# Attention output on one Trainium2 core: one fold matmul group for two heads, the halves of the value product added by GpSimd, and the hash in a head's first slot

**Profiler page.** One profiled execution on the slowest core, in us unless ns is written; L12 is line 12 of the kernel. 1 busy time (PEld: TensorE's weight loads), 2 busy tenths in 40 slices (PEclk: granted clock), 3 DMA queues, 4 the chain that ended last, 5 costly groups with the idle time before them and its releaser, 6 DMA issues.

```text
span 715.5 us, 13064 instructions
## 1 busy us (share of the span) xinstructions
PE 703.4 (98%) x4028; PEld 600.6 (84%) x4028; DVE 558.3 (78%) x897; ACT 489.0 (68%) x920; POOL 327.5 (46%) x300
## 2 busy tenths in 40 slices
PE   7999999999999999999999999999999999999996
PEld 4999999999999688888888888888888888888884
DVE  8999999999997787179972353798888788888884
ACT  7888887888887748289963453766656665676663
POOL 7887797788642520000000000364555655466453
PEclk9999999999999999999999999999999999999998
DMA  4215412133062479079970000232322533334221
GB/s 138 73 42 177 166 40 61 39 109 94 24 238 105 127 237 320 0 244 353 346 291 0 0 0 28 76 103 92 113 89 88 165 99 88 95 119 139 88 82 64
DMA packets 40530, 85.05 MB, mean 119 GB/s; under 512 B 5584, under 2 KB 9840, under 8 KB 40496
## 3 DMA queue, kind: packets, MB, share of 16 engines
q1 hardware_dynamic: 37776, 77.01, 32.4%
q0 software_dynamic: 2000, 6.98, 3.0%
q10 hardware_dynamic: 720, 0.64, 0.3%
HBM read 76.82 MB, written 6.68 MB: 117 GB/s over the span
## 4 chain that ended last, share of the span: by engine, by line
PE 95%; DVE 1%; POOL 1%; issue 1%; ACT 1%; DMA 1%; POOLq 0%; DVEq 0%; ACTq 0%
PE psA L1735 18%; PE psA L1629 12%; PE psA L1435 10%; PE ps L1465 9%; PE psA L1441 8%; PE psA L1759 6%; PE psA L1760 6%; PE psA L1763 6%; PE ps L1650 4%; PE ps L1651 4%; PE ps L1656 4%; PE ps L1476 3%; PE psA L1562 2%; PE ps L1409 1%; PE ps L1441 1%
## 5 line engine op out<-in xcount | busy, mean ns | idle before, releaser
L611 POOL TENSOR_TENSOR hres<-hexp,hres 128x512 f32<-128x512 f32 x46 | 60.0, 1305 | 295.8 <-DVE hres L1361 199.1
L683 ACT ACTIVATE pTh<-psA 128x384 fp32r<-128x384 f32 x192 | 83.8, 490 | 33.2 <-PE psA L1441 31.9
L978 DVE TENSOR_TENSOR pTl<-psA,pTh 128x384 fp32r<-128x384 f32 x192 | 97.9, 551 | 10.3 <-ACT pTh L683 8.8
L971 DVE TENSOR_SCALAR_CACHE_REDUCE psA<-psA 128x768 f32<-128x768 f32 x96 | 91.8, 956 | 1.3 <-PE psA L1435 1.2
L1435 PE MATMUL psA<-K,Q 128*128 128x384 f32 x384 | 89.7, 356 | 2.4 <-ACT probs L667 1.6
L667 ACT ACTIVATE probs<-psA,negmax 128x768 f32<-128x768 f32 x96 | 87.4, 910 | 0.1
L889 ACT ACTIVATE habs<-psA 128x512 f32<-128x512 f32 x48 | 28.7, 598 | 82.0 <-PE psA L1735 81.9
L1257 DVE TENSOR_TENSOR wil<-rawi,wih 128x512 fp32r<-128x512 f32 x48 | 78.2, 1632 | 0.0
L1241 DVE SCALAR_TENSOR_TENSOR hTl<-psA,hTh 128x512 fp32r<-128x512 f32 x32 | 21.9, 685 | 66.0 <-ACT hTh L788 66.0
L614 POOL TENSOR_TENSOR hsum<-hsum,hres 128x512 f32<-128x512 f32 x46 | 69.5, 1511 | 8.2 <-POOL hres L611 8.2
L1759 PE MATMUL psA<-woh,sh 128*128 128x512 f32 x180 | 70.0, 389 | 0.0
(11 more groups left out here) (260 smaller groups left out, 1688.6 us busy)
## 6 DMA issues: line engine op xcount, KB each, us to landing
w2s<-in_moe_w SPq DMA_DIRECT2D x9, 2048.0 KB, 8.8
w1s<-in_moe_w SPq DMA_DIRECT2D x9, 2048.0 KB, 8.2
rawi<-in_moe_w_in SPq DMA_DIRECT2D x48, 256.0 KB, 2.7
rawo<-in_moe_w_out SPq DMA_DIRECT2D x48, 256.0 KB, 2.8
raw<-in_qk SPq DMA_DIRECT2D x16, 384.0 KB, 3.0
vs<-in_v SPq DMA_DIRECT2D x16, 192.0 KB, 2.4
x_rows<-X SPq DMA_DIRECT2D x1, 1728.0 KB, 6.5
x_rows<-X SPq DMA_DIRECT2D x1, 1512.0 KB, 5.5
```

Source lines behind the costliest of these rows:

```text
L683: nc.scalar.activation(pTh[u // TPGR % 2][:, g * TPH:(g + 1) * TPH, u % TPGR * P:(u % TPGR + 1) * P], turn_ps(s)[:, g, 0:HALF].rearrange(" ...
L971: V.tensor_scalar(psA[u % 2][:, :, 0:HALF], psA[u % 2][:, :, 0:HALF], PENALTY, PENALTY, ALU.min, ALU.min, accum_out=negmax[:, u % 4:u % 4 ...
L978: V.tensor_tensor(pTl[u // TPGR % 2][:, g * TPH:(g + 1) * TPH, cols], turn_ps(s)[:, g, 0:HALF].rearrange("p (t n) -> p t n", t=TPH), pTh[u ...
```

**Starting point.**

| what | value |
|---|---|
| time, median of 3 runs | 717.47 us (716.77 to 717.57) |
| profiled execution: time, span | 717.43 us, 715.5 us |
| granted TensorE clock, mean | 0.997 of full |
| TensorE matmuls busy over the span | 703.4 us (98%) |
| VectorE busy | 558.3 us (78%) |
| ScalarE busy | 489.0 us (68%) |
| GpSimd busy | 327.5 us (46%) |
| chain that ended last | PE 95%, DVE 1%, POOL 1%, issue 1%, ACT 1%, DMA 1% |

**Computes.**

```python
def _attn_ref(q, k, v, proj):            # q, k, v: (2, 8, 768, 64), proj: (64, 6)
    scale = 1.0 / np.sqrt(D)
    q_bits = (np.einsum('bhsd,dk->bhsk', q, proj) > 0)
    k_bits = (np.einsum('bhsd,dk->bhsk', k, proj) > 0)
    powers = 2 ** np.arange(6)
    mask = np.sum(q_bits * powers, -1)[..., :, None] == np.sum(k_bits * powers, -1)[..., None, :]
    scores = scale * np.matmul(q, k.transpose(0, 1, 3, 2))
    scores = np.where(mask, scores, -1000000000.0)
    attn = np.exp(scores - np.max(scores, axis=-1, keepdims=True))
    attn = attn / (np.sum(attn, axis=-1, keepdims=True) + 1e-09)
    return np.matmul(attn, v)

def reference(**kwargs):
    attn_out = _attn_ref(...)
    x = attn_out.transpose(0, 2, 1, 3).reshape(B * S, H * D)      # 1536 x 512
    x = _moe_ref(x, ...)    # gate x @ w_gate + bias, best of 8 experts, relu MLP 512-1024-512
    return _moe2_ref(x, ...)                                      # softplus MLP 512-2048-512
```

**Patch.** In the kernel after, ScalarE copies a value product in two instructions, so that both halves lie in partitions 0 to 63 (`oT`, 64 x 2 x 384), and GpSimd adds them (`add_halves`) into `oT2`, the even head in partitions 0 to 63 and the odd head in 64 to 127. One fold of three matmuls (`fold_pair`) then serves the same 384 rows of two heads, with 144 columns, through a `foldg` with zeros where the other head's rows are, and one multiplication (`normalise_pair`) writes both heads. The last two heads (four groups) keep the fold of before. The twelve matmuls of a value product are spread over its slots as 2 (the end of the group before), 6 and 4 instead of 4, 4 and 4, and the 2 stand ahead of the slot's scores. The query is no longer scaled by GpSimd; VectorE's row maximum multiplies by the scale in place of a second minimum. The hash moves from a head's third slot to its first, and the fold of a pair stands in the fourth slot of each head.

```diff
 PAIRS = HEADS * TPB // TPGR
 SUMS = 4 * TPGR
 CONSTS = 4
+SINGLE = PAIRS - 4
+FOLDS = SINGLE // 2
+XPAIR = 2 * XROW
 MOE_BYTES = 139264
...
         probs_bits = [work(f"probs_bits{i}", [P, S], 67584 + 3072 * i, F32R) for i in range(2)]
         raw = [work(f"raw{i}", [P, S], 73728 + 3072 * i) for i in range(2)]
         vs = [work(f"vs{i}", [P, TPB, D], 79872 + 1536 * i) for i in range(2)]
-        oT = [work(f"oT{i}", [P, COLS], 82944 + 1536 * i) for i in range(2)]
+        oT = [work(f"oT{i}", [P, 2, COLS], 82944 + 4608 * i) for i in range(2)]
+        oT_end = [work(f"oT_end{i}", [P, COLS], 82944 + 4608 * i) for i in range(2)]
+        oT2 = [work(f"oT2_{i}", [P, COLS], 90624 + 1536 * i) for i in range(2)]
         bits = [work(f"bits{i}", [P, SHARE], 86016 + 768 * i) for i in range(2)]
         foldg = work("foldg", [P, HEADS * XROW], 93696)
         hashc = work("hashc", [P, STRIP + ROWS + 4], 98304)
...
         outv = out.rearrange("(n p) d -> n p d", p=P)
         BODIES = HEADS // 2
+
+        def hash_slots(j):
+
+            if type(j) is int and j in (0, BODIES - 2):
+                return (2 if j == 0 else 0, TPB + 2)
+            return () if type(j) is int and j == BODIES - 1 else (0, TPB)
+
+        def taken(G):
+
+            return 2 * G + 2 if type(G) is not int or G < SINGLE else SINGLE + G + 1
+
+        def folded(G):
+
+            return G - SINGLE + FOLDS + 1
         dv = sem("dv")
         bias_step, lg_step, above_ready, within_ready, lane_ready, pick_ready, gates_ready = map(
...
                 pool.wait_ge(signal, value)
                 pool.sem_inc(pool_waits, 1)
-            def scale(i, par):
-
-                wait_reg(raw_in[par], (i // 2 + 1) * 16 if type(i) is int else (i - par) * 8 + 16)
-                pool.tensor_scalar(qs[par][0:D, :], raw[par][0:D, :], -SCALE, None, ALU.mult).then_inc(scaled, 1)
-
             def split_first():
                 wait_reg(consts, 13)
                 wait_reg(raw_in[0], 16)
                 pool.tensor_copy(K1[0][0:D, :], raw[0][D:P, :]).then_inc(q_split, 1)
                 wait_reg(q_split, 1)
-                wait_reg(first_scaled, 1)
-                pool.tensor_copy(Q2[0][0:D, :], qs[0][0:D, :]).then_inc(q_split, 1)
+                pool.tensor_copy(Q2[0][0:D, :], raw[0][0:D, :]).then_inc(q_split, 1)
                 wait_reg(q_split, 2)
                 pool.sem_inc(q_split, 1)
                 wait_reg(zeroed, 4)
...
                                    ALU.subtract).then_inc(v_split, 1)
             split_first()
-            scale(1, 1)
             split_v(0, 0)
+
+            def add_halves(i, par, t):
+
+                wait_reg((k_split, v_split)[t], i + 1)
+                wait_reg(oT_ready, taken(i * 2 - 4 + t))
+                if par == 0 and not (type(i) is int and i == 2):
+                    wait_reg(out_done, i - 3 + t)
+                pool.tensor_tensor(oT2[t][par * D:(par + 1) * D, :], oT[t][0:D, 0, :], oT[t][0:D, 1, :], ALU.add).then_inc(summed, 1)
+                wait_reg(summed, i * 2 - 3 + t)
             def prepare(i, par):
                 split_qk(i, par)
-                scale(i + 1, 1 - par)
+                if not (type(i) is int and i < 2):
+                    add_halves(i, par, 0)
                 split_v(i, par)
+                if not (type(i) is int and i < 2):
+                    add_halves(i, par, 1)
             prepare(1, 1)
             prepare(2, 0)
...
             def take_oT(G, par):
                 act.wait_ge(pv_done, G + 1)
-                if not (type(G) is int and G < 2):
-                    act.wait_ge(out_done, G - 1)
-                nc.scalar.activation(oT[par][:, :], last_ps if type(G) is int and G == PAIRS - 1 else ps6[:, 0:COLS],
+                if not (type(G) is int and G >= SINGLE):
+                    if not (type(G) is int and G < 2):
+                        act.wait_ge(summed, G - 1)
+                    for x in range(2):
+                        nc.scalar.activation(oT[par][0:D, x, :], ps6[x * D:(x + 1) * D, 0:COLS], ACT.Copy).then_inc(oT_ready, 1)
+                    return
+                if G < SINGLE + 2:
+                    act.wait_ge(summed, G - 1)
+                else:
+                    act.wait_ge(out_done, folded(G - 2))
+                nc.scalar.activation(oT_end[par][:, :], last_ps if type(G) is int and G == PAIRS - 1 else ps6[:, 0:COLS],
                                      ACT.Copy).then_inc(oT_ready, 1)
             def body(j, first=False, last=False):
...
             def row_max(s, u):
                 dve.wait_ge(scores_done, s + 1)
-                V.tensor_scalar(psA[u % 2][:, :, 0:HALF], psA[u % 2][:, :, 0:HALF], PENALTY, PENALTY, ALU.min, ALU.min,
+                V.tensor_scalar(psA[u % 2][:, :, 0:HALF], psA[u % 2][:, :, 0:HALF], -SCALE, PENALTY, ALU.mult, ALU.min,
                                 accum_out=negmax[:, u % 4:u % 4 + 1]).then_inc(max_done, 1)
             def low_pT(s, u, g):
...
             def normalise(G, gm, col, b):
                 n = b * TPB + gm % 2 * TPGR
-                head = G // 2 if type(G) is int else (G - gm) // 2 + gm // 2
+                head = G // 2
+                of = slice(head % 2 * TPB, (head % 2 + 1) * TPB)
                 if gm % 2 == 0:
                     dve.wait_ge(den_ready, head + 1)
-                    V.reciprocal(inv[:, :], den[:, :]).then_inc(inv_ready, 1)
-                    dve.wait_ge(inv_ready, head + 1)
-                dve.wait_ge(out_done, G + 1)
+                    V.reciprocal(inv[:, of], den[:, of]).then_inc(inv_ready, 1)
+                    dve.wait_ge(inv_ready, head - HEADS + BODIES + 2)
+                dve.wait_ge(out_done, folded(G))
                 V.tensor_tensor(X[:, n:n + TPGR, bass.ds(col, XROW)],
                                 ps7[:, 0:TPGR * XROW].rearrange("p (t d) -> p t d", d=XROW),
-                                inv[:, gm % 2 * TPGR:(gm % 2 + 1) * TPGR].unsqueeze(2).broadcast_to([P, TPGR, XROW]), ALU.mult
+                                inv[:, of][:, gm % 2 * TPGR:(gm % 2 + 1) * TPGR].unsqueeze(2).broadcast_to([P, TPGR, XROW]), ALU.mult
                                 ).then_inc(x_ready, 1)
+
+            def normalise_pair(q, t, b):
+
+                if t == 0:
+                    dve.wait_ge(den_ready, q * 2 + 2)
+                    V.reciprocal(inv[:, :], den[:, :]).then_inc(inv_ready, 1)
+                    dve.wait_ge(inv_ready, q + 1)
+                dve.wait_ge(out_done, q * 2 + t + 1)
+                n = b * TPB + t * TPGR
+                V.tensor_tensor(X.rearrange("p t (h d) -> p t h d", d=XROW)[:, n:n + TPGR, bass.ds(q * 2 - b * H, 2), :],
+                                ps7[:, 0:TPGR * XPAIR].rearrange("p (t h d) -> p t h d", h=2, d=XROW),
+                                inv.rearrange("p (h g t) -> p g t h", h=2, g=2)[:, t, :, :].unsqueeze(3).broadcast_to([P, TPGR, 2, XROW]),
+                                ALU.mult).then_inc(x_ready, 1)
             def body(j, b, first=False, last=False):
                 for u in range(2 * TPB):
...
                     par = (u // TPB + 1) % 2
                     if not (last and u >= 2 * TPB - 2):
                         row_max(s + 2, u + 2)
-                    if u % TPB == 2 and not last:
+                    if u in hash_slots(j):
                         take_bits(i + 2, 1 - par)
                     if type(j) is int and j == BODIES - 2:
                         choose(u)
                     if last:
                         collect(u)
-                    if u % TPGR == 1 and not (first and u < 7):
-                        back = (u - 7) // TPB
-                        at = j * 2 + back
-                        of = at // H if type(at) is int else b
-                        normalise(j * 4 + (u - 7) // TPGR, (u - 7) // TPGR % 4, at * XROW - of * H * XROW, of)
+                    if last and u in (2, 5):
+                        normalise_pair(j - 1, u // TPGR, b)
+                    elif u % TPB == TPGR and not first and not last:
+                        normalise_pair(j - 1, u // TPB, (j - 1) * 2 // H if type(j) is int else b)
+                    if last and u in (7, 10):
+                        normalise(SINGLE + u // TPGR - 2, u // TPGR - 2, (HEADS - 2 - b * H) * XROW, b)
                     low_pT(s, u, 0)
                     low_pT(s, u, 1)
...
             for x in (Q2, K2):
                 for par in range(2):
                     V.memset(x[par][D:P, :].bitcast(F32), 0.0).then_inc(zeroed, 1)
-            dve.wait_ge(raw_in[0], 16)
-            V.tensor_scalar(qs[0][0:D, :], raw[0][0:D, :], -SCALE, None, ALU.mult).then_inc(first_scaled, 1)
             take_bits(0, 0)
             dve.wait_ge(z0k_done, 1)
             V.tensor_scalar(bits[1][:, :], ps6[:, 0:SHARE], bound_k, worth_k, ALU.is_ge, ALU.mult).then_inc(bits0k_ready, 1)
             dve.wait_ge(k_high, 1)
```

(95 more changed lines are left out.)

23 lines of the change are left out of this document (11 added, 12 removed).

**After the run.** The kernel now needs 1.0% more time.

The kernel after takes 724.07 us (723.33 to 726.43), the kernel before 717.43 us: ratio 1.010, 95% interval 1.0075 to 1.0125. The forecast was 713.3 us, 710.3 to 717.5.

What follows compares the result with a forecast made beforehand. It took TensorE to bound the attention slots, with VectorE and ScalarE close behind. 717.5 - 5.3 (folds) + 1.5 (unevenness) - 0.4 (start) = 713.3 us, range 710.3 to 717.5 us.

Steps and rivals of the forecast that it cites:

- the one that judged GpSimd: GpSimd in attention: loses the scaling, 2.13 us a head, gains two additions of about 1 us; no limit.
- The slow case: Each head: copies ahead of ScalarE's high parts, fold waiting for GpSimd's addition; 7 us of waits, 719.2 us; slower: 0.12.
- TensorE's saving: Attention folds on TensorE: 28 of 0.59 us become 14 of 0.80 us, 5.3 us less.
- The unevenness: Attention slots: hash slot light on TensorE, six-value slot the reverse, about one slot of buffering; 1.5 us lost.
- The start: Start of the kernel: the query no longer waits for its scaling, about 0.4 us gained.

**Why the prediction was wrong.**

The main cause: GpSimd is late, and TensorE waits for it. With the same arithmetic on every engine, but GpSimd's waits in another order and its one-time work moved behind an addition, the kernel took 715.05 us instead of 724.07. These 9.0 us turn a gain of 2.0 us (0.9974 of before, interval 0.9964 to 0.9984) into a loss of 6.6 us.

The step that failed is the one that judged GpSimd: it loses the scaling of 2.13 us a head, gains two additions of about 1 us, and so "it is no limit". The sum had no term for waits on it, and the runs show three, of 2.39, 0.47 and 2.83 us. Counting the work that comes and goes was the wrong measure, and so is the busy share, which is 46% before and 45% after. There are three reasons.

- **Hand-offs count.** In before a head takes GpSimd 13.71 us (114.59 to 128.30 in its timeline), of which it waits 2.22 us for TensorE: 11.49 us of its own. Less 2.13, plus two additions of 1.0, is 11.4 us. But the measured head is 12.98 us, because the program has semaphore waits on both sides of each addition: four gaps of 0.36, 0.52, 0.34 and 0.49 us. That is nearly as long as TensorE's new head of 13.07 us. The Trainium skill, "GPSIMD Engine Reference", section "Instruction dispatch", asks for a wait on the producer's semaphore between dependent GpSimd instructions, since consecutive ones are no barrier between its cores. The trace here shows the price, 0.18 us for one such wait and up to 0.52 us where several stand in a row. Putting the long-met waits first, so that they overlap the running operation, brought the time to 718.29 us.
- **The deadline moved.** Before, TensorE wanted only GpSimd's splits, and in steady heads these of q and k ended 4.4 to 4.6 us ahead of the scores that need them; a needless copy of 0.8 us in every head cost 0.7 us in all. Now the fold on TensorE wants the addition in a fixed slot, and the addition stands directly behind 7.6 us of splits. The same needless copy costs 5.9 us.
- **One-time work has nowhere to go.** The gate bias (2.3 us) and the first logits (3.0 us) stood ahead of the splits of an odd head, whose addition is the next one wanted. With 0.09 us of slack a head, that delay ends in waits of 2.39 and 2.83 us at the folds. Moving just this work gave 716.64 us. Putting the fold two slots later instead gave only 721.74 us, because a late GpSimd also holds the next head's scores.

The slow case that the prediction named had the doubled copies on ScalarE and a fold that waits for GpSimd's addition, cost 7 us of waits, gave 719.2 us, and got a chance of 0.12. Its second half was the right mechanism. It speaks of 0.5 us a head more than TensorE gains, but its sum sets the 7 us against the gain; by its words it would have given 724.5 us. That this is near the measured time is luck, for the waits were three and not one in each head. Its first half, the doubled copies, costs nothing in the steady heads: with one copy of each product left out they are as long as with both, within 0.03 us a body.

The other terms, read from the kernel of 715.05 us, in which GpSimd is not late. A body is two heads, eight make up attention, and bodies 1 to 5 are the steady ones:

- TensorE's saving was put at 5.3 us, 28 folds of 0.59 us becoming 14 of 0.80; that is 0.76 us for each of the seven bodies with a pair's folds. A pair's fold takes 0.64 us. A steady body gained 1.12 us, five of them 5.6 us, and the last two bodies gained nothing: the total is near the forecast because the two errors offset each other.
- The unevenness was put at 1.5 us over all. In the steady bodies no loss shows: with the value matmuls spread evenly they take 26.30 us instead of 26.12. The first body and the last two lose 3.2 us (0.67, 0.64 and 1.88). Leaving out a copy on ScalarE returns 2.6 us there; spreading the values evenly there returns 0.2 us in the first body and nothing in the last two together.
- The start was put at 0.4 us gained. The first scores of body 0 start between 11.03 and 11.87 us in runs with the same start, against 11.30 before: no gain is shown.
- Together 717.1 - 5.6 + 3.2 = 714.7 us, against 715.05 measured. Without the lateness the time would have been within the forecast's range, but with half of its gain: 2.0 us instead of 4.2.

The parts of the change are not worth their sum. In before, the values spread as 6, 4 and 2 alone cost 9.8 us, and the hash in the first slot alone nothing; in the kernel of 715.05 us, taking the hash back to the third slot costs 5.2 us. That slots of nearly equal work for TensorE are the reason fits these times, but it is argued and not shown: the even spread of the values in the kernel of 715.05 us took 715.37 us, the same within the noise. The unscaled query was not tried alone. Why bodies 6 and 7 lose as much as they do, beyond the share of the copies, stays open; the length of body 6 also moves by 0.8 us between kernels whose folds don't wait in it (27.57 us with GpSimd's waits reordered, 28.36 with the one-time work moved as well).

**What to carry to other kernels.**

When work moves to an engine with a low busy share, follow its own chain through one period, gaps between dependent instructions included, and compare that with the period of the engine that sets the pace; then look for the slot in which the result is wanted and for one-time work ahead of it. Put waits that are surely met ahead of the wait for the operation still running, and one-time work right behind the last thing that somebody waits for. The load of a slot is a property of all its parts: trying one part of a schedule change alone can show a loss, 9.8 us here, that the whole does not have.

**What the runs showed of the hardware.**

TensorE's granted clock after a wait. Stretches of the kernel after, around its two long waits, and then one of the kernel with the pair's first fold two slots later:

```profile
96.00:100.00 4.00, 1.61 (x11) 1.29 (x10) 2.17 (x7) 2.22 (x6) 2.81 (x3) 1.00 0.34 91
100.00:104.00 4.00, 4.00 (x31) 3.97 (x31) 3.16 (x7) 2.87 (x8) 2.98 (x5) 1.00 0.21 62
...
154.00:156.00 2.00, 0.57 (x4) 0.57 (x5) 0.00 (x0) 0.00 (x0) 1.28 (x2) 1.00 0.52 101
156.00:158.00 2.00, 2.00 (x13) 2.00 (x12) 1.25 (x3) 1.16 (x3) 1.48 (x3) 0.57 0.24 95
158.00:160.00 2.00, 2.00 (x8) 2.00 (x8) 1.41 (x3) 0.59 (x2) 1.50 (x3) 0.58 0.76 235
```
```profile
154.00:158.00 4.00, 3.78 (x16) 3.69 (x16) 1.03 (x3) 0.23 (x3) 2.71 (x4) 0.57 0.35 98
```

After the wait of 2.39 us (ending at 99.36) the clock stays at 1.00; after that of 2.83 us (ending at 155.43) it reads 0.57 and 0.58 over 4 us, which is mostly the lower of its two levels, 1.2 instead of 2.4 GHz. About 0.43 x 4 = 1.7 us are lost so, on top of the wait. Body 5 bears this out: it takes 30.63 us against 26.06 where GpSimd is not late, 4.57 us more, which is the wait and 1.74 us. The length of the wait alone doesn't decide. With the fold two slots later a wait of 2.35 us, ending at 154.22, was followed by 4 us at 0.57. In the kernel after with a needless copy on GpSimd in each head, a wait of 3.36 us was followed by stretches at 0.56 and 0.59. Waits of 1.94 us and less left the clock at 1.00.

The Trainium skill, "TensorE: Matmul & The Clock Gate", Part 1, says that the clock of an idle array is gated to half. The traces agree behind the waits of 2.35, 2.83 and 3.36 us, and not behind that of 2.39 us. A wait on an engine that should never idle can cost half as much again as it lasts.

The executions of the kernel after lie 3.1 us apart, those of before 0.8 us. The longest, 726.43 us, has a mean granted clock of 0.989 and the shortest, the traced one of 723.33 us, 0.996; the two between, of 723.45 and 724.68 us, have 0.992. So the drop may come behind more of the waits in some executions; that is not shown, since only one was traced.
